# Attention values formed as channel by token, with zero-padded value pairs as weights

## The diff under test

The value products have the values as weights (128 tokens by 96 channels: one head's values beside zeros) and the masked scores as the moving side, so that a pair of heads gives 96 channels by 128 tokens; the state product is turned in the same way and covers both heads with the block-diagonal state. The values are stored with 48 columns of zeros inside each pair, 576 columns instead of 384. The diagonal term is added to the masked scores on VectorE (two more instructions a unit), in place of GpSimd's product and VectorE's sum with it. The transposes and `take_y` are gone. Four pairs of 96 channels become three blocks of 128 rows: the first three pairs fill rows 0 to 95, and the fourth is spread over rows 96 to 127 of the three blocks through `last_sb`; the rows of the MLP's weights are put in that order. The products of zeros are removed. The order of some weight splits and VectorE steps at the start is changed.

```diff
-LCOLS = VN0 + DM
+VCOLS = 3 * HD
+LCOLS = VN0 + PAIRS * VCOLS
+XROWS = 2 * HD
+XLAST = P - XROWS
-W1_EARLY = 13
+W1_EARLY = 11
...
-            def batch_end(j, b):
...
-                nc.gpsimd.tensor_tensor(dv3, vn, du_sb[:, :].unsqueeze(2).broadcast_to([P, HEADS, HD]),
-                                        ALU.mult).then_inc(dv, 1)
...
             def round_x(j, b):
-                act.wait_ge(y_t, BATCH * j + b + 1)
-                dst = x_tile(j, 0)[:, :, :, b * CHUNK:(b + 1) * CHUNK]
-                nc.scalar.activation(dst, y_parts(j, b).unsqueeze(1), ACT.Copy).then_inc(x_round, 1)
+                n = BATCH * j + b
+                cols = slice(b * CHUNK, (b + 1) * CHUNK)
+                act.wait_ge(av, PAIRS * (n + 1))
+                nc.scalar.activation(x_tile(j, 0)[0:XROWS, :, :, cols], y_parts(j, b)[:, 0:KT, :].unsqueeze(1),
+                                     ACT.Copy)
+                if not is_start(n):
+
+                    act.wait_ge(x_rest, n)
+                for g in range(KT):
+                    nc.scalar.activation(last_sb[XROWS:P, g, :], y_parts(j, b)[g * XLAST:(g + 1) * XLAST, KT, :],
+                                         ACT.Copy).then_inc(x_last, 1)
+                act.wait_ge(x_last, KT * (n + 1))
+                nc.scalar.activation(x_tile(j, 0)[XROWS:P, :, :, cols], last_sb[XROWS:P, :, :].unsqueeze(1),
+                                     ACT.Copy).then_inc(x_round, 1)
...
-            def take_y(j, b):
...
-                nc.vector.tensor_tensor(y_sb[:, :], banks(j, b * PAIRS)[2][:, 0:DM], dv_sb[:, :],
-                                        ALU.add).then_inc(y_done, 1)
...
             def rest_x(j, b):
                 dve.wait_ge(x_round, BATCH * j + b + 1)
                 cols = slice(b * CHUNK, (b + 1) * CHUNK)
-                nc.vector.tensor_tensor(x_tile(j, 1)[:, :, :, cols], y_parts(j, b).unsqueeze(1),
-                                        x_tile(j, 0)[:, :, :, cols].bitcast(F32),
+                nc.vector.tensor_tensor(x_tile(j, 1)[0:XROWS, :, :, cols], y_parts(j, b)[:, 0:KT, :].unsqueeze(1),
+                                        x_tile(j, 0)[0:XROWS, :, :, cols].bitcast(F32), ALU.subtract)
+                nc.vector.tensor_tensor(x_tile(j, 1)[XROWS:P, :, :, cols], last_sb[XROWS:P, :, :].unsqueeze(1),
+                                        x_tile(j, 0)[XROWS:P, :, :, cols].bitcast(F32),
                                         ALU.subtract).then_inc(x_rest, 1)
...
                 for i in range(2):
                     op = nc.vector.tensor_tensor(at_sb[:, u % 2, i, :], banks(j, u)[0][i], mask[:, :], ALU.mult)
+                op.then_inc(scored, 1)
+                dve.wait_ge(scored, n + 1)
+                if p == 0:
+                    dve.wait_ge(du, BATCH * j + b + 1)
+                for i in range(2):
+                    h = 2 * p + i
+                    op = nc.vector.scalar_tensor_tensor(out=at_sb[:, u % 2, i, :], in0=ident[:, :],
+                                                        scalar=du_sb[:, b % 2, h:h + 1], in1=at_sb[:, u % 2, i, :],
+                                                        op0=ALU.mult, op1=ALU.add)
                 op.then_inc(masked, 1)
...
-            pe.wait_ge(warm, 1)
-            idle_products(13, h_ps[0][:, 2 * P:4 * P])
...
-            def transposes(j, b):
-                pe.wait_ge(y_done, BATCH * j + b + 1)
-                for g in range(KT):
-                    op = nc.tensor.transpose(y_parts(j, b)[:, g, :], y_sb[:, g * P:(g + 1) * P], ident[:, :])
-                op.then_inc(y_t, 1)
...
-                if isinstance(n, int) and n < UNITS + 2:
-                    idle_products(6, h_ps[u % 2][:, 2 * P:4 * P])
...
                     pe.wait_ge(state, 2 * (n - UNITS + 1))
-                    nc.tensor.matmul(y[:, 2 * p * HD:2 * (p + 1) * HD], rt[0:PROWS, :], st_sb[0:PROWS, b, p, :],
-                                     start=True, stop=False, skip_group_check=True)
+                    nc.tensor.matmul(y, st_sb[0:PROWS, b, p, :], rt[0:PROWS, :], start=True, stop=False,
+                                     skip_group_check=True)
                 pe.wait_ge(masked, n + 1)
                 for i in range(2):
-                    h = 2 * p + i
-                    op = nc.tensor.matmul(y[:, h * HD:(h + 1) * HD], at_sb[:, u % 2, i, :],
-                                          loaded(j, b)[:, VN0 + h * HD:VN0 + (h + 1) * HD],
-                                          start=tile0, stop=True, skip_group_check=True)
+                    v0 = VN0 + p * VCOLS + i * HD
+                    op = nc.tensor.matmul(y, loaded(j, b)[:, v0:v0 + XROWS], at_sb[:, u % 2, i, :],
+                                          start=tile0 and i == 0, stop=i == 1, skip_group_check=True)
                 op.then_inc(av, 1)
```

More of the change, by code:

```diff
@@ L70, in build @@
         ring = sb("ring", [P, 2, LCOLS])
-        y_sb = sb("y_sb", [P, DM])
+        last_sb = sb("last_sb", [P, KT, CHUNK])
         dq_sb = sb("dq_sb", [P, DM])
-        dv_sb = sb("dv_sb", [P, DM])
-        du_sb = sb("du_sb", [P, HEADS])
+        du_sb = sb("du_sb", [P, 2, HEADS])
         at_sb = sb("at_sb", [P, 2, 2, CHUNK])
@@ L87, in build @@
         ones = sb("ones", [P, 1])
-        warm_sb = sb("warm_sb", [P, 2 * P], mybir.dt.bfloat16)
         general = sb("general", [1, 1], mybir.dt.int32)
@@ L123, in build @@
         end, u_g = carve(end, HD)
-        fixed_g = ring[:, 0, 0:VN0]
+        fixed_g = ring[:, 0, :]
         looked = sem("looked")
@@ L147, in build @@
         powers = sem("powers")
-        warm = sem("warm")
         turned = sem("turned")
@@ L157, in build @@
         du = sem("du")
-        dv = sem("dv")
         unit = sem("unit")
+        scored = sem("scored")
         masked = sem("masked")
@@ L162, in build @@
         av = sem("av")
-        y_done = sem("y_done")
-        y_t = sem("y_t")
+        x_last = sem("x_last")
         x_round = sem("x_round")
@@ L221, in y_parts @@
         def y_parts(j, b):
-            return banks(j, b * PAIRS)[2][:, 0:DM].rearrange("p (g t) -> p g t", g=KT)
+            return banks(j, b * PAIRS)[2][0:XROWS, :].rearrange("p (g t) -> p g t", g=PAIRS)
         def batch_after(j, b):
@@ L268, in general_loads @@
                 for b in range(BATCH):
-                    sp.dma_start(stepped[at(j), b, :, 0:VN0].rearrange("o p c -> p o c"),
+                    sp.dma_start(stepped[at(j), b, :, :].rearrange("o p c -> p o c"),
                                  fixed_g.unsqueeze(1)).then_inc(g_stored, 16)
@@ L285, in general_loads @@
                         for b in range(BATCH):
[L286 to L291, removed]
+                            dst = stepped[at(j), b, i * PIECE:(i + 1) * PIECE, VN0:LCOLS]
+                            dst = dst.rearrange("o t (p s d) -> s p (o t) d", p=PAIRS, s=3)
+                            for side in range(2):
+                                first = q * rows + b * HEADS + side
+                                sp.dma_start(dst[2 * side, :, :, q * QE:(q + 1) * QE],
+                                             out_g[first:first + HEADS - 1:2, :, :]).then_inc(g_stored, 16)
+            sp.wait_ge(g_stored, 16 * BATCH * (TILES + 2 * TILES * PIECES * QUARTERS))
             sp.dma_start(ring[:, 0, :], stepped[0, 0]).then_inc(g_first, 16)
@@ L300, in load @@
                 sp.wait_ge(av, PAIRS * n)
-                sp.wait_ge(dv, n)
                 dst = ring[:, b % 2:b % 2 + 1, :]
@@ L342, in stream @@
             sp.wait_ge(av, UNITS * TILES)
-            sp.wait_ge(dv, BATCH * TILES)
+            sp.wait_ge(ktok, BATCH * TILES)
             for f in range(FT):
@@ L424, in batch @@
                 if is_start(n):
+                    pool.wait_ge(u_in, 16)
+                nc.gpsimd.tensor_tensor(dq_sb[:, :], dq_sb[:, :], u_sb[:, :], ALU.mult).then_inc(rku, 1)
+                if is_start(n):
                     pool.wait_ge(turned, 2 + PAIRS)
@@ L427, in batch @@
                                         ALU.mult).then_inc(ktok, 1)
-                if is_start(n):
-                    pool.wait_ge(u_in, 16)
-                nc.gpsimd.tensor_tensor(dq_sb[:, :], dq_sb[:, :], u_sb[:, :], ALU.mult).then_inc(rku, 1)
-            def batch_end(j, b):
[L433 to L439, removed]
-                nc.gpsimd.tensor_tensor(dv3, vn, du_sb[:, :].unsqueeze(2).broadcast_to([P, HEADS, HD]),
-                                        ALU.mult).then_inc(dv, 1)
             def mlp1_tile(j):
@@ L449, in mlp1_tile @@
                         batch(*following)
-                    if is_start(j) and i == 1:
-                        for f in range(W1_EARLY, FT):
+                    if is_start(j) and i < 2:
+                        for f in ((W1_EARLY,), range(W1_EARLY + 1, FT))[i]:
                             split_weights(w1_stage, w1_in, f)
-                    if following:
-                        batch_end(*following)
                     if last_tile(j) and i:
```

(120 more changed lines are left out.)

## The computation

```
# attention, per batch and head (4 x 8), over 768 tokens, head size 48
y[t]  = r[t] . (state + (u * k[t]) v[t]^T)
state = w * state + k[t] v[t]^T
x = y as (3072 tokens) x (384 channels)
# first MLP, 384 -> 2048 -> 384
h = x @ w_in;  g = h * tanh(log(1 + exp(h)));  x = g @ w_out
# second MLP, 384 -> 2048 -> 384
h = max(x @ w_in2, 0);  out = (h * h) @ w_out2
```

## Baseline

| | |
|---|---|
| time, median of 3 runs | 963.99 us (960.92 to 968.27) |
| profiled execution: its own time, its span | 967.24 us, 965.2 us |
| TensorE busy, share of the span | 953.9 us, 99% |
| VectorE busy | 398.9 us, 41% |
| ScalarE busy | 491.5 us, 51% |
| GpSimd busy | 289.5 us, 30% |
| chain that ended last | TensorE 93%, VectorE 2%, ScalarE 2% |
| mean granted TensorE clock (1 is full speed) | 0.991 |

### One profiled run, no edit

How to read it: one execution, slowest core, us unless ns; L and a number is a source line. 1 busy time by engine, 2 the same in 40 slices (tenths; PEclk the granted TensorE clock), 3 DMA queues, 4 the chain that set the end, 5 groups by cost and what they waited for, 6 DMA issues and landing times.

```text
span 965.2 us, 13518 instructions
## 1 busy us (share of the span) xinstructions
PE 953.9 (99%) x4765; PEld 784.9 (81%) x4765; DVE 398.9 (41%) x804; ACT 491.5 (51%) x849; POOL 289.5 (30%) x232
## 2 busy tenths in 40 slices
PE   8998999999999999999999999999999999999998
PEld 6877888888888888888887887888888888888887
DVE  6648655555555555555324642312213113123110
ACT  2367666666766666666678752333333233323322
POOL 5683411222111111112000647333333333333332
PEclk7999999999999999999999999999999999999999
DMA  8431121111111111111110320000000000000000
GB/s 306 169 124 66 62 76 61 50 50 50 49 49 49 49 49 49 49 50 50 44 55 0 98 66 1 1 33 0 0 33 0 0 33 0 33 0 0 33 1 33
DMA packets 9686, 46.30 MB, mean 48 GB/s; under 512 B 1200, under 2 KB 1328, under 8 KB 6704
## 3 DMA queue, kind: packets, MB, share of 16 engines
q1 hardware_dynamic: 9648, 45.82, 13.3%
HBM read 41.09 MB, written 4.72 MB: 47 GB/s over the span
## 4 chain that ended last, share of the span: by engine, by line
PE 93%; DVE 2%; ACT 2%; POOL 1%; issue 1%; DMA 0%; DVEq 0%; POOLq 0%; ACTq 0%
PE acc L1194 26%; PE h L1181 13%; PE acc L1198 13%; PE h L1183 13%; PE h L1182 13%; PE y_ps L1163 4%; PE a_ps L1120 4%; PE a_ps L1133 3%; PE h L1080 2%; PE y_ps L1158 2%; POOL w_sb L398 1%; PE y_ps L1096 1%; POOL g_sb L406 1%; ACT hidden L552 0%; DVE g_sb L901 0%
## 5 line engine op out<-in xcount | busy, mean ns | idle before, releaser
L1194 PE MATMUL acc<-g_sb,w_sb 128*128 128x512 f32 x1152 | 300.9, 396 | 0.3 <-ACT g_sb L526 0.3
L1194 PEld LDWEIGHTS acc<-g_sb,w_sb 128*128 128x128 f32 x1152 | 211.0, 188 | 42.1 <-ACT g_sb L526 0.5
L1181 PE MATMUL h<-x_sb,w_sb 128*128 (+1 forms) x576 | 228.5, 397 | 0.6 <-ACT hidden L546 0.6
L1183 PE MATMUL h<-x_sb,w_sb 128*128 (+1 forms) x576 | 224.6, 390 | 0.0
L1182 PE MATMUL h<-x_sb,w_sb 128*128 (+1 forms) x576 | 224.4, 390 | 0.0
L406 POOL TENSOR_TENSOR g_sb<-hidden,g_sb 128x512 fp32r<-128x512 f32 x96 | 123.5, 1287 | 241.1 <-ACT g_sb L526 241.1
L910 DVE SCALAR_TENSOR_TENSOR hidden<-h,hidden 128x512 f32<-128x512 f32 x96 | 66.4, 692 | 293.3 <-ACT hidden L621 277.0
L621 ACT ACTIVATE hidden<-h 128x512 f32<-128x512 f32 x96 | 57.4, 598 | 252.1 <-PE h L1183 252.1
L1198 PE MATMUL acc<-g_sb,w_sb 128*128 128x512 f32 x576 | 162.9, 390 | 0.3
L526 ACT ACTIVATE g_sb<-hidden 128x512 fp32r<-128x512 f32 x192 | 117.8, 626 | 70.4 <-PE acc L1198 44.6
L1198 PEld LDWEIGHTS acc<-g_sb,w_sb 128*128 128x128 f32 x576 | 107.8, 188 | 24.7 <-POOL g_sb L406 1.8
(11 more groups left out here) (112 smaller groups left out, 923.6 us busy)
## 6 DMA issues: line engine op xcount, KB each, us to landing
ring<-loads SPq DMA_DIRECT2D x21, 1152.0 KB, 5.1
x_sb<-weights SPq DMA_DIRECT2D x16, 384.0 KB, 6.6
ring<-weights SPq DMA_DIRECT2D x16, 384.0 KB, 3.2
out<-x_sb SPq DMA_DIRECT2D x5, 768.0 KB, 3.3
hidden<-loads SPq DMA_DIRECT2D x1, 1152.0 KB, 9.6
x_sb<-loads SPq DMA_DIRECT2D x1, 1152.0 KB, 11.7
out<-ring SPq DMA_DIRECT2D x3, 256.0 KB, 2.0
ring<-loads SPq DMA_DIRECT2D x1, 640.0 KB, 5.1
```

The costliest lines, as they stand in the source:

```text
L1181: nc.tensor.matmul(h_ps[i][:, :], wt[0], xs[0], start=k == 0, stop=False)
L1183: op = nc.tensor.matmul(h_ps[i][:, :], wt[1], xs[0], start=False, stop=k == KT - 1)
L1194: nc.tensor.matmul(acc[c][:, :], w_sb[:, part, f, DM + c * P:DM + (c + 1) * P], g_sb[:, i, 0, :], start=f == 0 and part == 0, stop=False)
```

## Expected

TensorE was taken to set the time almost everywhere, busy for 99% of the span. A steady gain of 2 to 3 us and 3 at the start summed to 5.5 less than 963.99: 958.5 us, range 946 to 971.

## Timing with the edit

The edit cost 2.2% of the run time.

The changed kernel took 984.85 us (median; 982.78 to 986.95). The ratio to the kernel before is 1.0218, with a 95% interval of 1.0184 to 1.0252: about 2.2% slower. The ratio compares fast runs: two of the six runs of the kernel before that were taken beside these, 982.66 and 983.44 us, were slow ones and are not in it. The forecast was 958.5 us with a range of 946 to 971.

What follows compares the result with a forecast made beforehand.

Steps and rivals of the forecast that it cites:

- the steady part gains 2 to 3 us: Later tiles, on TensorE: 80 units add 4 us, 20 batches without transposes give back 6.6, a gain of 2 to 3.
- Six records of 128 columns a unit: State and value products on TensorE in later tiles: about 0.66 us a unit instead of 0.61, priced by a score record.
- VectorE needs 2.0 us a unit in the first tile: First tile, up to about 51 us: VectorE takes over at 2.0 us a unit, against TensorE's 3.2 and 1.8 before.
- the 0.41 that was counted for them: First tile: VectorE's two masks cost 0.41 us start to start; two more instructions of that shape were expected.
- TensorE was called mostly idle: First tile after the change: TensorE, mostly idle without its six warming products a unit, may start the MLP at low clock.
- the start gains 3 us: Start, up to about 51 us: a net gain of 3 us was counted.
- 5 less 2 to 3 less 1: Terms for the start: first five units gain some 5 us, the rest lose 2 to 3, ScalarE's longer rounding takes one.
- TensorE may enter the MLP at its low clock: End of the first tile: TensorE, mostly idle then, may start the MLP at its low clock; no separate size given.
- the strongest slower case: Longer mask step unhidden: TensorE waits about 0.6 us in 20 batches, plus 8 us at half clock, giving 976 us.
- the longer rounding on ScalarE: Start of the kernel: ScalarE's longer rounding was expected to take back one us of the gain.

## Review

### Why the prediction was wrong

The main cause of the measured outcome is the diagonal term on VectorE in the first 137 us. Without its two instructions a unit (a unit is one pair of heads of a batch) the kernel took 968.40 us instead of 984.85, a ratio of 1.0027 to the kernel before instead of 1.0218. Of these 16.45 us, 7.3 are waits for GpSimd: with the identity read from PSUM, and nothing else changed but the two copies that put it there, every diagonal instruction fell from up to 1.93 us to 0.35 us and the kernel took 977.52. The other 9.1 go with the instructions themselves and the waits that only they need. Less than half of the diagonal's price is paid in the first tile: in the traces with and without it, the first MLP product starts at 59.48 and 53.43 us, and the 181st at 137.23 and 123.67, so 6.1 us are lost before the MLP and 7.5 more among its first 180 products.

- **That the steady part gains 2 to 3 us: right, and a little low.** Six records of 128 columns a unit were put at 0.66 us, and 0.66 was measured; the transposes of a batch are gone. Between the 181st and the 1441st MLP product the changed kernel won 3.8 us back.
- **That VectorE needs 2.0 us a unit in the first tile: this step failed.** From the first unit's mask to the seventeenth's the changed kernel took 41.8 us, 2.61 a unit, where the kernel before took 36.1, 2.26 a unit. With the identity in PSUM the pace was 2.46, without the diagonal 2.25. So the stretching costs 0.15 a unit, and the unstretched instructions 0.21, no more than the 0.41 that was counted for them. Two things were missing. The forecast priced the diagonal as two more masks, "of that shape". The shape is the same and the operands are not: a mask reads scores from PSUM and took 0.27 to 0.29 us in all 192 records, while the diagonal reads two tensors from SBUF and took 0.35 us beside an idle GpSimd and up to 1.93 us beside a busy one. The Trainium skill, on the page "SBUF — State Buffer" (section "Who interferes with whom"), states that a VectorE instruction with two SBUF inputs contends with a GpSimd instruction that reads SBUF, and that one with at most one SBUF input does not, outside modes that use both ports. The trace agrees: 0.34 to 0.35 us in all 192 records once one input lay in PSUM. And TensorE was called mostly idle, with no price for its units at half clock: without the diagonal the chain of the first tile runs mostly over TensorE, at 2.20 us a unit with a granted clock of 0.50, so 2.0 was out of reach even there.
- **That the start gains 3 us: wrong by sign.** Its own terms, 5 less 2 to 3 less 1, add up to 1 to 2 and not to 3. The first five units gained 2.6 us where some 5 were counted, and the next eleven lost 8.7 where 2 to 3 were. The first MLP product came 8.2 us later, and the 181st 19.3 us later. The forecast ended its account of VectorE at the first product and counted the units behind it as TensorE's own time only; that put at nothing a stretch which lost 11.1 us. GpSimd's weight splits, 1.84 to 1.93 us each, run on from 65 to 76 us and from 122 to 130 us, and the diagonal of the units between the first MLP steps waited for them. The granted clock also fell to half from 129.9 to 133.3 us, after TensorE had waited 1.67 us for a diagonal: six down products took 2.24 us at 129.57 and 1.42 at 134.70. That the wait brought the clock down is not shown.
- **That TensorE may enter the MLP at its low clock: it did, and it is not the main cost.** An up product took 0.48 us at 59.8 us and 0.24 at 62.1. With the products of zeros put back the clock was full from 20 to 44 us, and the kernel took 988.96 us, 4.1 more. With them and the identity in PSUM it took 976.73, against 977.52 without them. What a full clock would be worth with the diagonal gone was not measured.
- **That the strongest slower case is a mask step which no longer hides behind a down step, in 20 batches, plus 8 us of half clock: the first half named the right wait in the wrong place.** The mask step did become the wait, 15.8 us in all, but in the first tile and in the first MLP groups. After 137 us no diagonal instruction was stretched, and TensorE had no gap between 140 and 500 us. So that the measured time lies beyond the 976 us of this case does not bear it out.

The stretching could have been read before the change. Two rows of VectorE in the trace of the kernel before show one instruction, with both tensors in SBUF, at 0.68 us beside an idle GpSimd and at 2.30 us beside GpSimd's weight splits (third row, three of them):

```profile
26.73 0.68 DVE L826 TENSOR_TENSOR hidden<-hidden,pi_sb 128x512 f32<-128x512 f32 x1
...
42.39 2.30 DVE L826 TENSOR_TENSOR ring<-ring,pi_sb 128x512 f32<-128x512 f32 x1
...
41.88 6.25 POOL L398 TENSOR_TENSOR w_sb<-x_sb,w_sb 128x768 fp32r<-128x768 f32 x3
```

Without the diagonal the kernel still fell 5.7 us behind by its 181st MLP product, which the steady gain took down to 1.7. The low clock, the longer rounding on ScalarE and the remainder's second piece on VectorE (0.55 to 2.03 us there, with both tensors in SBUF) are all in its trace, and the order of weight splits and VectorE steps at the start was changed too; they were not taken apart, and that part stays open.

### What to carry to other kernels

Price an instruction by a row with the same operands in the same memories, not only the same shape: in these traces a VectorE instruction with both tensors in SBUF waited for the GpSimd instruction that ran beside it, so that 0.35 us became up to 1.93 beside weight splits of 1.85. Where padding that keeps an engine busy is taken out, add up the engine that takes over, and go on until the first engine has no gaps again (here 137 us, not 51). Work moved onto an engine that has room on average (41% busy here) is paid where it has none.

### What the runs showed of the hardware

TensorE's clock rose late in the kernel before. Its windows show TensorE busy without a gap at half clock from 16 to 26 us, with the DMA engines busy for all of the time (columns: stretch, length, busy time and instructions of TensorE, clock, DMA share, GB/s):

```profile
16.00:20.00 4.00, 4.00 (x22) 0.50 0.99 418
20.00:24.00 4.00, 4.00 (x21) 0.50 1.03 402
24.00:26.00 2.00, 2.00 (x11) 0.50 1.05 384
```

With the products of zeros put back into the changed kernel, TensorE was less busy (6.36 of 10 us from 10 to 20 us, at a DMA share of 1.00) and its clock was full already from 20 us. What set the moment is not known.

In the changed kernel the clock column has 1.00 for the first 60 us, while the products took twice as long as later (0.48 us an up product, then 0.24): in that stretch the durations tell the clock, and the column does not: the first change of clock that this trace records is at 61.6 us.
